# Block 2's channel MLP in six tiles of 512 tokens instead of eight of 384

### Which function is being tuned?

```python
for t in range(S):                                   # recurrence, per batch and head
    state = f[:, :, t, :, None] * state + np.einsum('bhd,bhe->bhde', k[:, :, t], v[:, :, t])
    y[:, :, t] = np.einsum('bhd,bhde->bhe', q[:, :, t], state)
...
xn = (x - mu) / np.sqrt(var + 1e-06) * g_ln          # block 1: layer norm, channel MLP
x = x + np.maximum(xn @ w_ch1, 0.0) @ w_ch2
...
h = np.maximum(xt @ w_tok1, 0.0) @ w_tok2            # block 2: token MLP (xt: x transposed)
u = x + h.transpose(0, 2, 1)
out = u + np.maximum(u @ w_ch1, 0.0) @ w_ch2         # block 2: channel MLP, d_ch = 1536
```

### What does the change do?

Block 1 keeps its eight tiles of 384 tokens. Block 2's channel MLP takes six tiles of four chunks (512 tokens), so a tile can span two batch items. A hidden bank is filled to its 512 columns. The ring of block 2 has four banks (2, 3, 0, 1) instead of five, and there are four accumulators (banks 4 to 7). The buffers of the activations and the hidden features grow to 512 columns; `xs_hi` and `xs_lo` of the token MLP share their place with `o_sb`, which keeps its three slots. The core of the diff:

```diff
+WC = 4
+WT = WC * CH
+ENDT = HALVES + B * NC // WC
...
 def bank_uses():
     at, before, held = {}, {}, {}
-    n_banks, count = 2, 0
-
-    def use(name):
-        nonlocal count
-        i = count % n_banks
-        count += 1
+
+    def use(name, i):
         at[name], before[name] = i, held.get(i)
         held[i] = name
+    first = itertools.cycle((3, 4))
     for k in range(KD):
-        use(("in", 0, k))
-    use(("up", 0))
+        use(("in", 0, k), next(first))
+    use(("up", 0), next(first))
     for n in range(HALVES):
         for f in range(NF):
             if (t := n * NF + f + 1) < HALVES * NF:
-                use(("up", t))
+                use(("up", t), next(first))
             if n + 1 < HALVES and 0 <= f - INPUT_AT < KD:
-                use(("in", n + 1, f - INPUT_AT))
+                use(("in", n + 1, f - INPUT_AT), next(first))
     for t in range(TILES):
-        use(("out", t))
+        use(("out", t), next(first))
+    second = itertools.cycle((2, 3, 0, 1))
     for k in range(KD):
-        use(("in", HALVES, k))
-    n_banks, count = 5, 0
-    for n in range(HALVES, 2 * HALVES):
-        if n == HALVES:
-            use(("up", n * NF))
-            use(("up", n * NF + 1))
+        use(("in", HALVES, k), next(second))
+    use(("up", HALVES * NF), next(second))
+    use(("up", HALVES * NF + 1), next(second))
+    for n in range(HALVES, ENDT):
         for f in range(NF):
-            if (t := n * NF + f + 2) < 2 * HALVES * NF:
-                use(("up", t))
-            if n + 1 < 2 * HALVES and 0 <= f - INPUT2_AT < KD:
-                use(("in", n + 1, f - INPUT2_AT))
+            if (t := n * NF + f + 2) < ENDT * NF:
+                use(("up", t), next(second))
+            if n + 1 < ENDT and 0 <= f - INPUT2_AT < KD:
+                use(("in", n + 1, f - INPUT2_AT), next(second))
     return at, before
...
-        act_hi, act_lo = sb("act_hi", [P, 2, KD, HT], F32R), sb("act_lo", [P, 2, KD, HT], F32R)
-        hid_hi, hid_lo = sb("hid_hi", [P, HID, HT], F32R), sb("hid_lo", [P, HID, HT], F32R)
+        act_hi, act_lo = sb("act_hi", [P, 2, KD, WT], F32R), sb("act_lo", [P, 2, KD, WT], F32R)
+        hid_hi, hid_lo = sb("hid_hi", [P, HID, WT], F32R), sb("hid_lo", [P, HID, WT], F32R)
...
-            xs_hi, xs_lo = (sb(n, [P, HC, DIM], F32R, scope) for n in ("xs_hi", "xs_lo"))
             g_hi, g_lo = (sb(n, [P, 2, KT, DIM], F32R, scope) for n in ("g_hi", "g_lo"))
+            with ExitStack() as inner:
+                xs_hi, xs_lo = (sb(n, [P, HC, DIM], F32R, inner) for n in ("xs_hi", "xs_lo"))
             o_sb = sb("o_sb", [P, OR, DIM], scope=scope)
...
-        ring, hid_banks, acc = bank[0:3], bank[3:5], bank[5:8]
-        hid_banks2 = hid_banks + ring
+        ring, acc, acc_wide = bank[0:3], bank[5:8], bank[4:8]
...
-        def n_res(r, n, j=HC - 1):
-            return (r * 2 * HALVES + n) * HC + j + 1
+        def n_res(r, n, j=None):
+            before = n * HC if n < HALVES else HALVES * HC + (n - HALVES) * WC
+            return r * 2 * TILES + before + (chunks_of(n) if j is None else j + 1)
+
+        def chunks_of(n):
+            return HC if n < HALVES else WC
+
+        def width(n):
+            return chunks_of(n) * CH
+
+
+        def place(n, j):
+            return (n // 2, n % 2 * HC + j) if n < HALVES else divmod((n - HALVES) * WC + j, NC)
...
             def store(r, n):
-                for j in range(HC):
-                    i = (n - HALVES) * HC + j
-                    c = (n % 2) * HC + j
+                for j in range(WC):
+                    i = (n - HALVES) * WC + j
+                    b, c = place(n, j)
                     sy.wait_ge(s_res, n_res(r, n, j))
-                    engine.dma_start(out[n % HALVES // 2, c * P:(c + 1) * P, :], o_sb[:, i % OR, :]).then_inc(
+                    engine.dma_start(out[b, c * P:(c + 1) * P, :], o_sb[:, i % OR, :]).then_inc(
                         s_out[i % OR], 16)
...
             def up(r, t):
-                src = bank_of(t < HALVES * NF)[BANK_AT["up", t]]
+                w = width(t // NF)
                 ac.wait_ge(s_up, n_t(r, t))
                 hidden_free(r, t)
-                engine.activation(hid_hi[:, t % HID, :], src[:, 0:HT], ACT.Relu).then_inc(s_hid_hi)
+                engine.activation(hid_hi[:, t % HID, 0:w], bank[BANK_AT["up", t]][:, 0:w], ACT.Relu).then_inc(s_hid_hi)
...
             def residual(r, n):
-                b, h = n % HALVES // 2, n % 2
-                for j in range(HC):
-                    c = h * HC + j
-                    dst = x[:, b, c, :]
+                for j in range(chunks_of(n)):
+                    b, c = place(n, j)
+                    dst, src = x[:, b, c, :], (acc if n < HALVES else acc_wide)[j][:, 0:DIM]
                     ve.wait_ge(s_acc, n_res(r, n, j))
                     if n >= HALVES:
-                        i = (n - HALVES) * HC + j
+                        i = (n - HALVES) * WC + j
                         dst = o_sb[:, i % OR, :]
                         if i >= OR:
                             ve.wait_ge(s_out[i % OR], n_out(r, i - OR))
-                    engine.tensor_tensor(dst, acc[j][:, 0:DIM], x[:, b, c, :], ALU.add).then_inc(s_res)
+                    engine.tensor_tensor(dst, src, x[:, b, c, :], ALU.add).then_inc(s_res)
...
             def bank_free(r, use):
                 before = BANK_BEFORE[use]
                 if before is None:
+                    if use[1] >= HALVES:
+                        te.wait_ge(s_g, n_g(r, B - 1))
                     return
...
             def block_input(r, n, k):
-                b, h = n % HALVES // 2, n % 2
-                pb = bank_of(n < HALVES)[BANK_AT["in", n, k]]
+                pb = bank[BANK_AT["in", n, k]]
                 bank_free(r, ("in", n, k))
                 te.wait_ge(s_const, 64)
-                for j in range(HC):
-                    c = h * HC + j
+                for j in range(chunks_of(n)):
+                    b, c = place(n, j)
                     if n < HALVES:
...
             def up(r, t):
                 n, f = t // NF, t % NF
-                pb = bank_of(n < HALVES)[BANK_AT["up", t]]
+                w = width(n)
+                pb = bank[BANK_AT["up", t]][:, 0:w]
                 cols = slice(f * P, (f + 1) * P)
                 bank_free(r, ("up", t))
                 te.wait_ge(s_act, n_in(r, n))
                 te.wait_ge(s_wlo, n_w(r, KD - 1 if n < HALVES else 3 * KD + 1))
                 for k in range(KD):
-                    hi, lo = act_hi[:, n % 2, k, :], act_lo[:, n % 2, k, :]
-                    engine.matmul(pb[:, 0:HT], w1_hi[:, k, cols], hi, start=k == 0, stop=False)
-                    engine.matmul(pb[:, 0:HT], w1_hi[:, k, cols], lo, start=False, stop=False)
-                    m = engine.matmul(pb[:, 0:HT], w1_lo[:, k, cols], hi, start=False, stop=k == KD - 1)
+                    hi, lo = act_hi[:, n % 2, k, 0:w], act_lo[:, n % 2, k, 0:w]
+                    engine.matmul(pb, w1_hi[:, k, cols], hi, start=k == 0, stop=False)
+                    engine.matmul(pb, w1_hi[:, k, cols], lo, start=False, stop=False)
+                    m = engine.matmul(pb, w1_lo[:, k, cols], hi, start=False, stop=k == KD - 1)
                 m.then_inc(s_up)
...
             def down(r, t):
...
-                for j in range(HC):
+                for j in range(chunks_of(n)):
                     cols = slice(j * P, (j + 1) * P)
-                    dst = acc[j][:, 0:DIM]
+                    dst = (acc if n < HALVES else acc_wide)[j][:, 0:DIM]
...
             def acc_free(r, n, j):
                 if n == HALVES:
-                    te.wait_ge(s_g, n_g(r, B - 1))
+                    te.wait_ge(s_xm, n_tile(r, TILES - 1))
...
-                for n in range(HALVES, 2 * HALVES):
+                for n in range(HALVES, ENDT):
                     for f in range(NF):
-                        if (t := n * NF + f + 2) < 2 * HALVES * NF:
+                        if (t := n * NF + f + 2) < ENDT * NF:
                             up(r, t)
                         down(r, n * NF + f)
-                        if n + 1 < 2 * HALVES and 0 <= f - INPUT2_AT < KD:
+                        if n + 1 < ENDT and 0 <= f - INPUT2_AT < KD:
                             block_input(r, n + 1, f - INPUT2_AT)
```

More of the change, by code:

```diff
@@ L1 @@
+import itertools
 from contextlib import ExitStack
@@ L220, in n_in @@
         def n_in(r, n, k=KD - 1):
-            return (r * 2 * HALVES + n) * KD + k + 1
+            return (r * ENDT + n) * KD + k + 1
         def n_t(r, t):
-            return r * 2 * HALVES * NF + t + 1
+            return r * ENDT * NF + t + 1
         def n_down(r, t):
-            return (r * 2 * HALVES + t // NF) * (NF - 1) + t % NF + 1
-        def n_res(r, n, j=HC - 1):
-            return (r * 2 * HALVES + n) * HC + j + 1
+            return (r * ENDT + t // NF) * (NF - 1) + t % NF + 1
+        def n_res(r, n, j=None):
[7 more added lines that the diff above has]
```

(41 more changed lines are left out.)

### Where does the old version spend its time?

One profiled execution on the slowest core, in us unless ns is written; L12 is line 12 of the kernel. 1 busy time (PEld: TensorE's weight loads), 2 busy tenths in 40 slices (PEclk: granted clock), 3 DMA queues, 4 the chain that ended last, 5 costly groups with the idle time before them and its releaser, 6 DMA issues.

```text
span 877.3 us, 13070 instructions
## 1 busy us (share of the span) xinstructions
PE 810.9 (92%) x5472; PEld 765.8 (87%) x5472; DVE 427.2 (49%) x858; ACT 208.1 (24%) x415; POOL 89.1 (10%) x62
## 2 busy tenths in 40 slices
PE   2659999999999999999999788999999999999996
PEld 2438889898898988989899788899999999999996
DVE  6867686755767657674331666422222232222221
ACT  2313322222322223222223333112212121121210
POOL 2512200100001000000003333000000000000000
PEclk9999999999999999999999989999999999999999
DMA  7351312122121221230002130000000000000000
GB/s 199 107 160 31 92 32 62 31 62 61 31 63 31 61 62 31 61 104 1 1 1 72 40 105 0 1 1 28 1 28 1 28 28 1 28 1 28 1 28 31
DMA packets 34258, 38.01 MB, mean 43 GB/s; under 512 B 15249, under 2 KB 33169, under 8 KB 34193
## 3 DMA queue, kind: packets, MB, share of 16 engines
q1 hardware_dynamic: 34192, 37.11, 14.0%
HBM read 32.38 MB, written 4.72 MB: 42 GB/s over the span
## 4 chain that ended last, share of the span: by engine, by line
PE 86%; DVE 5%; issue 2%; DMA 2%; ACT 2%; POOL 1%; SPq 1%; DVEq 0%; POOLq 0%
PE bank L930 12%; PE bank L915 12%; PE bank L917 12%; PE bank L916 11%; PE bank L931 11%; PE bank L932 11%; DVE xs_lo L695 3%; PE bank L856 2%; PE bank L863 2%; PE bank L835 2%; PE bank L903 2%; PE bank L872 1%; PE bank L846 1%; DMA vs<-in_v_n 1%; DMA fs<-in_f_t 1%
## 5 line engine op out<-in xcount | busy, mean ns | idle before, releaser
L676 DVE SCALAR_TENSOR_TENSOR hid_lo<-bank,hid_hi 128x384 fp32r<-128x384 f32 x192 | 106.9, 557 | 336.9 <-ACT hid_hi L479 336.9
L930 PE MATMUL bank<-w_hi,hid_hi 128*128 128x384 f32 x576 | 200.2, 348 | 0.0
L479 ACT ACTIVATE hid_hi<-bank 128x384 fp32r<-128x384 f32 x192 | 94.3, 491 | 445.2 <-PE bank L917 445.2
L915 PE MATMUL bank<-act_hi,w_hi 128*128 128x384 f32 x576 | 197.3, 342 | 2.5 <-DVE act_lo L668 1.4
L917 PE MATMUL bank<-act_hi,w_lo 128*128 128x384 f32 x576 | 193.8, 336 | 0.0
L916 PE MATMUL bank<-act_lo,w_hi 128*128 128x384 f32 x576 | 193.3, 336 | 0.0
L932 PE MATMUL bank<-w_hi,hid_lo 128*128 128x384 f32 x576 | 192.8, 335 | 0.0
L931 PE MATMUL bank<-w_lo,hid_hi 128*128 128x384 f32 x576 | 192.7, 335 | 0.0
L930 PEld LDWEIGHTS bank<-w_hi,hid_hi 128*128 128x128 f32 x576 | 108.1, 188 | 6.4 <-issue 3.1
L915 PEld LDWEIGHTS bank<-act_hi,w_hi 128*128 128x128 f32 x576 | 108.9, 189 | 3.1 <-DVE act_lo L668 1.7
L916 PEld LDWEIGHTS bank<-act_lo,w_hi 128*128 128x128 f32 x576 | 108.9, 189 | 0.0
(11 more groups left out here) (65 smaller groups left out, 679.9 us busy)
## 6 DMA issues: line engine op xcount, KB each, us to landing
fs<-in_f_t SPq DMA_DIRECT2D x32, 168.0 KB, 2.4
ks<-in_k_t SPq DMA_DIRECT2D x32, 168.0 KB, 2.6
qs<-in_q_t SPq DMA_DIRECT2D x32, 168.0 KB, 3.0
vs<-in_v_n SPq DMA_DIRECT2D x32, 144.0 KB, 3.2
stage<-in_w_ch SPq DMA_DIRECT2D x6, 768.0 KB, 5.4
stage<-in_m_ch SPq DMA_DIRECT2D x6, 768.0 KB, 4.5
out<-o_sb SPq DMA_DIRECT2D x24, 192.0 KB, 2.0
stage<-in_w_tok SPq DMA_DIRECT2D x2, 768.0 KB, 6.6
```

The costliest lines, as they stand in the source:

```text
L479: engine.activation(hid_hi[:, t % HID, :], src[:, 0:HT], ACT.Relu).then_inc(s_hid_hi)
L676: engine.scalar_tensor_tensor(hid_lo[:, t % HID, :], src, 0.0, hid_hi[:, t % HID, :].bitcast(F32), ALU.max, ALU.subtract).then_inc(s_hid)
L915: engine.matmul(pb[:, 0:HT], w1_hi[:, k, cols], hi, start=k == 0, stop=False)
L930: engine.matmul(dst, hid_hi[:, i, cols], w2_hi[:, f, :], start=f == 0, stop=False)
```

### What were the times without the change?

| | |
|---|---|
| median of 3 runs | 880.97 us (879.77 to 881.35) |
| the profiled execution | 879.1 us, span 877.3 us, granted TensorE clock 0.99 |
| TensorE busy (PE) | 810.9 us, 92% |
| VectorE, ScalarE, GpSimd busy | 427.2 us (49%), 208.1 us (24%), 89.1 us (10%) |
| first up matmul of block 2 | starts at 563.48 us |
| last matmul | starts at 870.36 us |

### Did it help?

About level: a run takes 0.31% more time than it did.

The changed kernel takes 883.36 us (881.22 to 885.86, 11 runs), the kernel before 880.65 us (878.9 to 883.2, 11 runs). The ratio is 1.0031 with a 95% interval of 1.0016 to 1.0047: slower by 0.3%, or 1.4 to 4.1 us.

What follows compares the result with a forecast made beforehand. The prediction took TensorE to bound block 2, with the copies hidden. From 881.0 us it took 2.9 us for fewer up matmuls, about 0 at the start and added 1.0 at the end: 879.1, stated as 879.0 us, range 876.8 to 880.9.

Steps and rivals of the forecast that it cites:

- The cost per matmul: Block 2's up matmuls: each costs 13.3 ns beyond its columns, so 216 fewer of them save 2.9 us.
- Block 2's channel MLP as a whole: Block 2's matmuls: 864 ups become 648 of 512 columns, saving 2.9 us; the 864 downs and 72 transposes stay.
- The start of block 2: First transposes: bank waits of 0.32 and 0.30 us go, but three wider VectorE splits give that back: about 0.
- The end: Last tile: the fourth chunk's addition waits for the first chunk's store in the three-slot output buffer, adding 1.0 us.
- The inner tiles: Block 2's tiles before the last: the next tile's up projection covers the addition's wait for a store.
- The way to slower: Block 2: the 13.3 ns grow with columns (231 ns for 512), nothing gained, end's 1.0 us makes 882.0 us; slower 0.08.

### Why was the prediction wrong?

The forecast was 879.0 us (876.8 to 880.9), slightly faster; measured were 883.36 us, 0.3% slower than the 880.65 us of the kernel before. **The main cause is that matmuls of 512 and of 384 columns now alternate.** In the kernel before, up and down groups both streamed 384 columns, all 173.3 ns apart. Now each step goes from 512 to 384 and back, and after each change the first six to nine matmuls are spaced irregularly: twelve downs take 2.106 us instead of 2.080 and nine ups 2.081 instead of 2.040. That is 67 ns a step (one up and one down group), 3.6 us for the 54 steps that have no transposes beside them, more than the 2.9 us that the fewer matmuls save. With the downs widened to 512 columns as well, at the cost of unused work, both excesses were gone (2.72 and 2.04 us, 12 and 9 times 226.7 ns), and in the steps of that run that kept 384 columns both were there; with the copies out of PSUM cut back to 384 columns both stayed; with two ups and then two downs each group, twice as long, paid the same excess once, block 2's channel MLP became 2.33 us shorter, and the time went to 879.88 us, level with before (ratio 0.9995, 0.9979 to 1.0011).

Step by step:

- *The cost per matmul.* The prediction took the 13.3 ns by which 173.3 ns exceeds 384 columns at 2.4 GHz as a fixed cost of every matmul, so 216 fewer matmuls would save 2.9 us. The size was right: 512 columns take 226.7 ns wherever the length stays the same. The step that failed is to apply it to a stream of mixed lengths, as if the only cost of a matmul beside its columns were those 13.3 ns: the changes of length cost another 3.6 us, for which the sum had no term, and they fell on the down matmuls too, which it left alone. The number came from a stretch in which all matmuls had one length; the only changes of length in it, from transposes to ups, already showed the uneven spacing (0.17, 0.19, 0.18 us).
- *Block 2's channel MLP as a whole, from its first up to its last matmul.* Forecast -2.9 us; the trace has +0.67 us without stall (306.88 to 307.55). Worked out: 864 x 173.3 ns less 648 x 226.7 ns is -2.88, the changes of length +3.62, and -0.07 is left for the transposes, which come in 15 groups instead of 21, and the changes beside them.
- *The start of block 2.* Forecast about 0; measured -0.18 us. TensorE's two waits (0.32 and 0.30 us) among the first transposes went, and its wait for VectorE's wider splits grew from 1.17 to 1.74 us, so what was gained came back for the most part, as argued.
- *The end.* Forecast +1.0 us, since three slots of the output buffer serve a tile of four chunks and the last addition must wait for a store; measured +1.08, with an idle time of 1.04 us that the landing of the store ended. With four slots it was gone. Right.
- *The inner tiles.* "Elsewhere the next tile's up projection covers it" held for stores of about 2.0 us. In the profiled run of the changed kernel one store took 3.71 us, the addition waited 2.91 us for it, and TensorE lost 0.77 us. A margin that fits the median landing need not fit the slowest. With two ups and then two downs one such wait was 3.20 us, and TensorE lost nothing.
- *The way to slower.* It was named at 882.0 us, but by another mechanism, with a chance of 0.08 for any slower outcome: 231 ns for every 512-column matmul. The mean spacing of an up group between two downs is indeed 231 ns (2.081 / 9), yet ups that follow ups have 226.7. The cost does not grow with the columns; it falls due once per group, and nine matmuls happen to spread it to that mean.

Together -0.18 + 0.67 + 1.08 = 1.57 us are shown by the traces, and 0.8 us more in the one trace in which a late store held TensorE; the measured difference is 2.7 us, its interval 1.4 to 4.1 us. What the remaining microsecond is, if it is real, stays open. The landing of the last store and the closing instructions took 6.01 us in the one trace of the kernel before and 6.27 to 6.69 in the five traces with six tiles, which may be part of it, and the part ahead of block 2 scatters by 4.5 us between those five.

### What carries over to other kernels?

Count not only matmuls and columns but changes of length: here each cost 26 ns (512 to 384 columns) or 41 ns (384 to 512), so a wider tile for one of two alternating products can lose what it saves; keep lengths equal, or group the products so that they change less often. When a tile grows, count every ring that serves it, the output slots too. And when two runs are to be told apart by less than 1%, compare the stretch that the change touches, because the time of the whole run can point the other way.

### What did the runs show of the hardware?

- The excess behind a change of length has a fixed pattern. From 128 or from 512 columns to 384, the second to the sixth distance between starts are on average 168 (from 128) or 175 (from 512), 177.5, 185, 176 and 182 ns, and then 173.3, in the kernel before (behind transposes), in the kernel after, and with two downs in a row, to the nanosecond from the third on. The first distance is 171 ns behind 512 columns and 258 ns behind a transpose. From 384 to 512 the excess is spread over nine distances (224 to 236 ns, then 226.7). What in TensorE causes it no run here shows.
- The transient is over within one group: 18 ups in a row cost 4.121 us, that is 2.081 for the first nine and 2.040 for the next.
- In a stream where every matmul has a weight load of its own, the spacing was 173.3 ns at 384 columns and 226.7 ns at 512, at a granted clock of 1.00: 128 columns more cost 53.4 ns, as near as the rounding allows 128 columns / 2.4 GHz (53.3 ns), and 13.3 ns come on top at both lengths. The Trainium skill, in "TensorE: Matmul & The Clock Gate", section "Back-to-back issue gap", says that in such a stream both operations set the spacing, and gives a fixed 2.5 ns on top of columns / 2.4 GHz for a matmul alone. The traces here agree that the addition is the same at both lengths; its size in this stream of fp32r pairs is 13.3 ns, and the measurement decides. The section's sustained figure of about 131 ns for 512 columns is not seen here: 226.7 ns is the smallest regular spacing.
- Stores of one 192 KB chunk landed 1.9 to 4.3 us after their issue in the kernel before and 1.9 to 4.0 in the kernel after, with a median of 2.0.
